# Ramps moved ahead of g's high halves, and VectorE's order changed, in the first tile of a fused attention and two-layer kernel

**Trace summary.** How to read it: one execution, slowest core, us unless ns; L and a number is a source line. 1 busy time by engine, 2 the same in 40 slices (tenths; PEclk the granted TensorE clock), 3 DMA queues, 4 the chain that set the end, 5 groups by cost and what they waited for, 6 DMA issues and landing times.

```text
span 881.1 us, 16061 instructions
## 1 busy us (share of the span) xinstructions
PE 871.0 (99%) x6528; PEld 712.0 (81%) x6528; DVE 607.6 (69%) x993; ACT 415.8 (47%) x739; POOL 0.8 (0%) x10
## 2 busy tenths in 40 slices
PE   8999999999999999999999999999999999999997
PEld 7777888888888888878888888888888888888886
DVE  8899987677777777745677865556556565565653
ACT  5655544344435334433455644544544544544543
POOL 0000000000000000000000000000000000000000
PEclk9999999999999999999999999999999999999999
DMA  6754332225123221301443301101001001000001
GB/s 189 217 172 149 119 113 77 76 61 172 41 78 119 72 79 49 109 2 36 161 163 107 144 1 72 37 1 72 36 1 73 36 0 73 36 1 0 36 1 39
DMA packets 31343, 66.53 MB, mean 76 GB/s; under 512 B 3232, under 2 KB 18080, under 8 KB 29728
## 3 DMA queue, kind: packets, MB, share of 16 engines
q1 hardware_dynamic: 30992, 65.39, 22.6%
q10 hardware_dynamic: 272, 0.05, 0.0%
HBM read 47.35 MB, written 18.09 MB: 74 GB/s over the span
## 4 chain that ended last, share of the span: by engine, by line
PE 96%; DVE 2%; issue 1%; DMA 0%; ACT 0%; SPq 0%; ACTq 0%; DVEq 0%
PE ps L555 45%; PE ps L514 44%; PE ps L352 2%; PE ps L441 2%; PE ps L393 1%; PE ps L426 1%; PE ps L248 1%; DMA raw_sb<-raw 0%; DVE dec_sb L314 0%; DVE dec_sb L301 0%; PE ps L404 0%; DVE w_hl L503 0%; DVE h_sb L570 0%; DVE kx_sb L310 0%; DVE am_sb L366 0%
## 5 line engine op out<-in xcount | busy, mean ns | idle before, releaser
L555 PE MATMUL ps<-g_hl,w_hl 128*128 128x512 f32 x1728 | 428.6, 392 | 0.0
L514 PE MATMUL ps<-x_hl,w_hl 128*128 128x512 f32 x1728 | 423.5, 390 | 2.5 <-ACT a_sb L566 2.2
L514 PEld LDWEIGHTS ps<-x_hl,w_hl 128*128 128x128 f32 x1728 | 323.8, 188 | 72.0 <-DVE w_hl L503 2.5
L555 PEld LDWEIGHTS ps<-g_hl,w_hl 128*128 128x128 f32 x1728 | 321.1, 188 | 70.6 <-DVE g_hl L586 0.4
L582 ACT ACTIVATE g_hl<-g_sb 128x512 fp32r<-128x512 f32 x192 | 120.6, 628 | 152.0 <-DVE g_sb L575 147.5
L586 DVE TENSOR_TENSOR g_hl<-g_sb,g_hl 128x512 fp32r<-128x512 f32 x192 | 131.9, 687 | 58.4 <-ACT g_hl L582 58.3
L599 DVE TENSOR_SCALAR a_sb<-h_sb 128x512 f32<-128x512 f32 x96 | 41.0, 427 | 140.0 <-ACT h_sb L593 140.0
L593 ACT ACTIVATE h_sb<-ps,bias 128x512 f32<-128x512 f32 x96 | 66.1, 688 | 120.5 <-PE ps L514 120.5
L607 ACT ACTIVATE h_sb<-a_sb 128x512 f32<-128x512 f32 x96 | 60.7, 633 | 66.3 <-DVE a_sb L602 66.3
L566 ACT ACTIVATE a_sb<-ps,bias 128x512 f32<-128x512 f32 x96 | 65.8, 685 | 42.6 <-PE ps L514 42.0
L570 DVE SCALAR_TENSOR_TENSOR h_sb<-a_sb 128x512 f32<-128x512 f32 x96 | 65.9, 687 | 21.4 <-ACT a_sb L566 21.4
(11 more groups left out here) (68 smaller groups left out, 303.2 us busy)
## 6 DMA issues: line engine op xcount, KB each, us to landing
w_raw<-w SPq DMA_DIRECT2D x32, 384.0 KB, 3.4
raw_sb<-raw SPq DMA_DIRECT2D x22, 448.0 KB, 4.6
x_dram<-o_hl SPq DMA_DIRECT2D x6, 1536.0 KB, 5.9
x_hl<-x_dram SPq DMA_DIRECT2D x6, 1536.0 KB, 6.4
raw_sb<-raw SPq DMA_DIRECT2D x22, 228.4 KB, 3.2
v_sb<-v_in SPq DMA_DIRECT2D x24, 192.0 KB, 2.8
out<-o_hl SPq DMA_DIRECT2D x17, 256.0 KB, 2.1
x_dram<-y_sb SPq DMA_DIRECT2D x40, 96.0 KB, 2.1
```

The costliest lines, as they stand in the source:

```text
L514: mm = pe.matmul(ps[:, bank, :], w_hl[:, j, a, k * P:(k + 1) * P], x_hl[:, slot, c, k, :], start=k == 0 and i == 0, stop=k == KT - 1 and i ...
L555: mm = pe.matmul(ps[:, O_BANK + k, :], w_hl[:, j, a, DM + k * P:DM + (k + 1) * P], g_hl[:, m % 3, c, :], start=j == 0 and i == 0, stop=j = ...
```

**Starting point.**

- time, median of 3 runs: 882.89 us (882.6 to 883.04)
- the profiled execution's own time: 882.88 us
- its span: 881.1 us
- TensorE (PE) busy: 871.0 us, 99%
- VectorE (DVE) busy: 607.6 us, 69%
- ScalarE (ACT) busy: 415.8 us, 47%
- hidden products, L514: 423.5 us, 1728 of 390 ns
- output products, L555: 428.6 us, 1728 of 392 ns

**Reference program.**

```
x = q, k, v, alpha (4 batches, 8 heads, 768 steps, head 48):
    state = alpha[t] * state + outer(k[t], v[t]);  y[t] = q[t] @ state
x = y by tokens                      # 3072 x 384
h = x @ w_in1                        # 384 -> 2048
g = h if h >= 1, 0 if h <= -1, else (h + 1)^2 / 4
x = g @ w_out1                       # 2048 -> 384
h = x @ w_in2;  g = h * cos(h);  out = g @ w_out2
```

**Change tried.** ScalarE: in steps 2 to 14 the ramp of step m+1 is taken in step m, ahead of g's high half m (ramp 2 is taken in step 1, right behind ramp 1). VectorE: g's low half comes ahead of the weight's low half, and in steps 1 to 15 the chunk's preparation (`later`) comes ahead of both.

```
         def act_mlp(act, s, urgent=None, later=None):
             for m in range(STEPS):
-                act_ramp(act, s, m)
+                if not 2 <= m < FT:
+                    act_ramp(act, s, m)
+                if m == 1:
+                    act_ramp(act, s, 2)
...
                 if later is not None and m < FT:
                     later(act, m)
+                if 2 <= m < FT - 1:
+                    act_ramp(act, s, m + 1)
                 if m < FT:
                     act_g_hi(act, s, m)
...
                 if urgent is not None:
                     urgent(dve, m)
+                if 1 <= m < FT and later is not None:
+                    later(dve, m)
+                dve_g_lo(dve, s, m)
                 if m + EARLY_W < FT:
                     w_lo(dve, s, m + EARLY_W)
-                dve_g_lo(dve, s, m)
...
-                if later is not None:
+                if later is not None and not 1 <= m < FT:
                     later(dve, m)
```

**Outcome.** New time over old: 0.9971, so close to no change.

The changed kernel takes 880.53 us (median of 9 runs, 879.91 to 881.21) against 883.04 us before (9 runs, 882.60 to 883.32). The ratio is 0.9971, 95% interval 0.9963 to 0.9979: faster by 2.5 us, 0.29%. The forecast was 880.8 us in a range of 880.3 to 882.3. The profiled execution took 880.53 us, its span is 878.7 us, and the instructions are as many as before, 16061. TensorE is busy 871.4 us (871.0 before), so it does the same work with less standing still.

What follows compares the result with a forecast made beforehand. The prediction took TensorE to bound the kernel almost everywhere where the change acts. From 882.9 us it took off 2.2 us of waits and added 0.1 us lost, giving 880.8 us, range 880.3 to 882.3.

Steps and rivals of the forecast that it cites:

- The waits for the ramp: TensorE before hidden products 3, 4 and 5: waits of 0.52, 0.16 and 1.52 us go, 2.20 us in all.
- The ramps would run near 39.5, 45.5 and 51 us: ScalarE's ramps 2, 3 and 4, moved ahead, run before TensorE reaches the hidden products near 42.7, 48.6 and 53.1 us.
- The tight places of VectorE: Steps 2 and 3: VectorE done near 50.6 and 56.0 us, TensorE there near 50.9 and 56.1; 0.1 us lost allowed.
- VectorE's new order only costs: g's low half stands behind the preparation, 2.0 us, instead of a weight's low half, 0.95 us; later little slack changes.
- The strongest way to the other side: VectorE, 98% busy, delays g's low half 0.5 us in some seven steps: 3.5 us lost against 2.2 won, about 884.2 us.

**Why the prediction came out right, and which of its steps did not.**

The main cause: before the change, three ramps (ScalarE's first operation on a hidden product, which the next hidden product waits for) stood on ScalarE behind g's high halves (each g is split into a high half by ScalarE and a low half by VectorE), and those waited for VectorE's gates, the two operations that form g. So hidden products 3, 4 and 5 waited 0.52, 0.16 and 1.52 us, 2.20 us together, for a ramp whose input was there before: ramp 4 ran at 54.28 us on a product that ended at 51.55. With the ramps ahead the changed kernel has none of these waits; hidden product 5 starts at 53.07 us instead of 55.12, and the time fell by 2.5 us, from 883.04 to 880.53 us. The new ramp order alone took 881.73 us (ratio 0.9983), a gain of 1.4 us; VectorE's new order alone took 883.22 us (ratio 1.0), no gain. With both, VectorE prepares the next chunk of the recurrence in the gap that an early ramp leaves it in step 14, and the rest of the gain comes.

- *The waits for the ramp are what there is to win, 2.20 us.* Right in cause, small in size. Counted from the start of hidden product 0, TensorE was 2.21 us ahead at hidden product 5 and 2.66 us at hidden product 17; with the 0.56 us that the changed kernel loses at the places below, some 3.2 us were won. The listed waits leave out that nine products after a wait are shown with 2.32 us instead of 2.20, and a fourth delay, at hidden product 11 near 85.5 us, that shows only as idle time of the weight loads.
- *The ramps would run near 39.5, 45.5 and 51 us, and TensorE would reach the hidden products near 42.7, 48.6 and 53.1 us.* Right: the ramps ran at 39.58, 45.36 and 50.85 us, and the products started at 42.63, 48.62 and 53.07 us. In the kernel before ScalarE idled 2.44 us for a gate with the next ramp queued behind it, though that ramp's input ended at 45.48 us. The Trainium skill, "TensorE: Matmul & The Clock Gate", section "Architectural detail: the array is 16× 32×32, not 1× 128×128", says that ScalarE and VectorE take their instructions strictly first in, first out. The trace agrees.
- *The tight places of VectorE would cost 0.1 us.* Undersized. The forecast had g's low half 2 done at 50.6 us and TensorE there near 50.9. The low half ended at 50.84 us (50.15 and 0.69), and TensorE would have been there at 50.66, 2.04 us after the start of hidden product 4 at 48.62, as products that follow back to back are apart: output product 2 started 2.28 us after hidden product 4, 0.24 us lost. At output product 3 (56.16 us) nothing was lost. A place that the forecast did not look at cost 0.32 us more: ahead of output product 1 one chunk's small products waited for a tile that VectorE finished at 45.41 us, because TensorE now came there 0.6 us earlier. These 0.56 us, where 0.1 was allowed, and the 3.2 us won, where 2.20 was counted, work against each other, so part of the closeness, 880.5 against 880.8 us, is luck.
- *VectorE's new order only costs, and later little slack is lost or won.* This step failed. With the old order of VectorE under the new ramps the gain was 1.4 us instead of 2.5 (881.73 against 883.15 us), and with nothing but the preparation of step 14 put back behind g's low half 1.8 us (881.43 against 883.19 us). In both, hidden product 17 started about 1.15 us later than in the changed kernel, counted from hidden product 0. An early ramp waits for its hidden product, 2.87 us in step 14, and g's high half waits behind it, so VectorE idles 2.1 us before g's low half unless something else stands there. The preparation of 2.1 us (104.76 to 106.86) fits in. Behind it, it pushes the gate of step 15 back by 2.02 us, ramp 16 too, and hidden product 17 waits 0.94 us. The forecast of the whole was safe from this only because both parts of the change were in it.
- *The strongest way to the other side: g's low half 0.5 us late in each of some seven steps with a preparation, 884.2 us.* It did not come. No output product of the changed kernel has a listed wait. The only delay of one by g's low half that the timeline of the first tile shows is the 0.24 us at output product 2.
- That the last wait sets the time was not in the forecast and matters for the sum: with ramp 4 alone put back the kernel took 883.38 us, the whole gain lost: TensorE, 0.8 us ahead at hidden product 4, then waited 2.24 instead of 1.52 us at hidden product 5 and started it no earlier (23.50 us from hidden product 0, 23.30 before). A part of the 883.38 us may be a fall of TensorE's clock, told below; the six faster runs have a median of 883.05 us, still no gain beyond 0.1 us. With ramps 2 and 3 put back the kernel took 881.20 us. The three waits summed to the right number because all three were taken away.

**What to carry to other kernels.**

When a listed wait names an instruction whose own input was ready long before, look at what stands ahead of it in its engine's queue, and move it ahead of the instruction that waits for a slower engine. Then look at what now stands behind the moved one: its waiting is passed on, here to VectorE, and work that depends on neither (a preparation for later) should be put into the new gap. Waits in a row on one engine are not separate sums: check whether a later one is set by a chain that the earlier ones do not touch, for then removing the earlier ones alone gives nothing.

**What the runs showed of the hardware.**

With ramp 4 alone put back, TensorE stood still for 2.24 us from 52.95 us on in the profiled execution, and its clock then fell. Stretches of 1 us of that kernel (columns: stretch, length, then busy time of PE, PEld, DVE, ACT and POOL with the number of instructions, the granted clock, the DMA share and GB/s):

```profile
52.00:53.00 1.00, 0.95 (x5) 0.45 (x3) 0.97 (x3) 0.20 (x1) 0.00 (x0) 1.00 0.51 132
53.00:54.00 1.00, 0.00 (x0) 0.00 (x0) 1.00 (x2) 1.00 (x3) 0.00 (x0) 1.00 0.70 258
54.00:55.00 1.00, 0.00 (x0) 0.00 (x0) 0.97 (x2) 1.00 (x4) 0.00 (x0) 1.00 0.01 3
55.00:56.00 1.00, 0.81 (x4) 0.70 (x5) 1.00 (x3) 0.78 (x2) 0.00 (x0) 1.00 0.00 0
56.00:57.00 1.00, 1.00 (x5) 0.82 (x4) 1.00 (x2) 0.00 (x0) 0.00 (x0) 0.71 0.00 0
57.00:58.00 1.00, 1.00 (x4) 0.52 (x2) 0.96 (x2) 0.00 (x0) 0.00 (x0) 0.50 0.23 40
58.00:59.00 1.00, 1.00 (x23) 0.74 (x26) 0.02 (x1) 0.63 (x2) 0.00 (x0) 0.50 0.82 273
59.00:60.00 1.00, 1.00 (x37) 0.88 (x31) 0.77 (x3) 1.00 (x3) 0.00 (x0) 0.58 1.13 400
```

The granted clock is 0.50, the lower of its two levels, for over 3 us, and the fall comes about 1 us after the engine is busy again. From hidden product 5 to output product 3 it takes 4.72 us (23.50 to 28.22 us from hidden product 0) instead of 3.19 in the kernel before (23.30 to 26.49), so the fall costs 1.5 us here. In the profiled execution of the kernel before, with a wait of 1.52 us in the same place, the granted clock stays at 1.00. The Trainium skill, "TensorE: Matmul & The Clock Gate", section "What's actually happening", says that a monitor halves the clock from 2.4 to 1.2 GHz by how busy the engine has recently been; the level in this trace agrees. Five of the eleven runs of this kernel took 884.0 to 885.2 us, the other six 882.5 to 883.4; the medians of the two groups are 1.4 us apart. The mean granted clock of a whole run is 0.997 or 0.998 in the five and 0.999 or 1.000 in the six, which fits such a fall in each of the five. But of the eleven only one was profiled, and many runs of the other kernels with 0.998 are no longer than those with 1.000, so it is not shown. The wait was avoidable, and so was this: a wait that grows can cost more than its length.
